# All eight query and key projections ahead of the values, over six PSUM banks, with a GpSimd copy of the keys' high part

### Which function is being tuned?

```python
logits = x @ w_gate                    # top 2 of 4 experts, softmax of the two: w
for e in range(E):
    q = x @ wq[e]
    k = x @ wk[e]
    v = x @ wv[e]
    scores = scale * (q @ k.transpose(0, 2, 1))
    scores = np.where(causal, -1000000000.0, scores)
    scores = scores - scores.max(-1, keepdims=True)
    a = np.exp(scores)
    a /= a.sum(-1, keepdims=True) + 1e-09
    ye = a @ v @ wo[e]
    ...                                # out += gate weight of e * ye
```

### What was edited?

All eight groups are projected ahead of the values, keys ahead of queries in each pair of experts. They go round six banks instead of four and two. TensorE's scores of steps 0 and 1 come after the third and the fifth of the six value tiles, and ScalarE's exponentials of these steps between the evacuations of the values. ScalarE writes the keys' high part to its own partition half only; GpSimd copies it to the other half, by a multiplication with ones.

```diff
-        PROJ = [(m, hf) for e2 in range(EP) for m in (e2, EP + e2) for hf in range(2)]
+        PROJ = [(m, hf) for e2 in range(EP) for m in (EP + e2, e2) for hf in range(2)]
         NPROJ = len(PROJ)
-        LATE = 3
-        LATE_STEP = 4
-        EARLY = NPROJ - LATE
+        NKEYS = NPROJ // 2
+        BANKS = 6
 
         def proj_bank(g):
-            return sc_ps[:, g % 4 // 2, g % 2, 0:TH] if g < EARLY else (ms_ps, yb_ps)[(g - EARLY) % 2][:, 0:TH]
+            n = g % BANKS
+            return sc_ps[:, n // 2, n % 2, 0:TH] if n < 4 else (ms_ps, yb_ps)[n - 4][:, 0:TH]
+
+        V_BEFORE = 3, 5
...
GpSimd, at the start of each batch
+            def keys_across(b, g):
+                m, hf = PROJ[g]
+                pool.wait_ge(qk_hi, b * NPROJ + g + 1)
+                ts = slice(hf * TH, (hf + 1) * TH)
+                for h in range(2):
+                    own, other = sides(h)
+                    e = m % EP * 2 + h
+                    last = pool.tensor_tensor(k_hi[other, e, ts], k_hi[own, e, ts].bitcast(F32),
+                                              ones[own, 0:1].to_broadcast([HALF, TH]), ALU.mult)
+                last.then_inc(k_both, 1)
+
             with pool.Fori(0, B) as b:
+                for g in range(NPROJ):
+                    if PROJ[g][0] >= EP:
+                        keys_across(b, g)
...
ScalarE, proj_out and walk
-                        nc.scalar.activation(k_hi[own, e, ts], proj_bank(g)[own, :], ACT.Copy)
-                        last = nc.scalar.activation(k_hi[other, e, ts], proj_bank(g)[own, :], ACT.Copy)
+                        last = nc.scalar.activation(k_hi[own, e, ts], proj_bank(g)[own, :], ACT.Copy)
...
-                for g in range(EARLY):
+                for g in range(NPROJ):
                     proj_out(b, g)
                 for tt in range(NC):
                     v_evac(b, tt)
-                exps(b, 0)
-                exps(b, 1)
-                proj_out(b, EARLY)
+                    if tt + 1 in V_BEFORE:
+                        exps(b, V_BEFORE.index(tt + 1))
...
-                    if rd == 0:
-                        proj_out(b, EARLY + 1)
                     p_out(b, rd)
                     if rd + 1 < ROUNDS:
                         exps(b, 2 * rd + 2)
-                        if rd == 0:
-                            proj_out(b, EARLY + 2)
                         exps(b, 2 * rd + 3)
...
VectorE's walk loses its late proj_out calls in the same way
...
TensorE
                 for j in range(nb):
-                    if n == LATE_STEP:
-                        pe.wait_ge(qk_lo, b * NPROJ + NPROJ - 1 + j)
...
-                if 4 <= g < EARLY:
-                    pe.wait_ge(qk_lo, b * NPROJ + g - 3)
-                if g >= EARLY + 2:
-                    pe.wait_ge(qk_lo, b * NPROJ + g - 1)
+                if g >= BANKS:
+                    pe.wait_ge(qk_lo, b * NPROJ + g - BANKS + 1)
...
-                for g in range(EARLY):
+                for g in range(NPROJ):
                     projected(b, g)
                 pe.wait_ge(o_ok, b * NC)
                 pe.wait_ge(stage_lo, NP)
-                for tt in range(NC // 2):
+                for tt in range(NC):
                     values(b, tt)
-                pe.wait_ge(qk_lo, b * NPROJ + EARLY)
-                scores(b, 0)
-                for tt in range(NC // 2, NC):
-                    values(b, tt)
-                scores(b, 1)
-                projected(b, EARLY)
+                    if tt + 1 == V_BEFORE[0]:
+                        pe.wait_ge(qk_lo, b * NPROJ + NPROJ)
+                        pe.wait_ge(k_both, b * NKEYS + NKEYS)
+                    if tt + 1 in V_BEFORE:
+                        scores(b, V_BEFORE.index(tt + 1))
                 pe.wait_ge(v_out, b * NC + NC)
...
-                    if rd == 0:
-                        projected(b, EARLY + 1)
                     turned(b, rd)
-                    if rd == 0:
-                        projected(b, EARLY + 2)
```

More of the change, by code:

```diff
@@ L246, in build @@
         qk_lo = sem("qk_lo")
+        k_both = sem("k_both")
         v_full = sem("v_full")
@@ L373, in score_width @@
             return (nk * P, 1) if nk <= WIDE else (nk * P // 2, 2)
-        PROJ = [(m, hf) for e2 in range(EP) for m in (e2, EP + e2) for hf in range(2)]
+        PROJ = [(m, hf) for e2 in range(EP) for m in (EP + e2, e2) for hf in range(2)]
         NPROJ = len(PROJ)
-        LATE = 3
-        LATE_STEP = 4
-        assert score_width(step(LATE_STEP)[2] + 1) == (TH, 2)
-        EARLY = NPROJ - LATE
+        NKEYS = NPROJ // 2
+        BANKS = 6
         def proj_bank(g):
-            return sc_ps[:, g % 4 // 2, g % 2, 0:TH] if g < EARLY else (ms_ps, yb_ps)[(g - EARLY) % 2][:, 0:TH]
+            n = g % BANKS
+            return sc_ps[:, n // 2, n % 2, 0:TH] if n < 4 else (ms_ps, yb_ps)[n - 4][:, 0:TH]
+        V_BEFORE = 3, 5
         assert KT == 3
@@ L864, in proj_out @@
                 for h in range(2):
-                    own, other = sides(h)
+                    own, _ = sides(h)
                     e = m % EP * 2 + h
```

### What did one profiled run look like?

How to read it: one execution, slowest core, us unless ns; L and a number is a source line. 1 busy time by engine, 2 the same in 40 slices (tenths; PEclk the granted TensorE clock), 3 DMA queues, 4 the chain that set the end, 5 groups by cost and what they waited for, 6 DMA issues and landing times.

```text
span 849.7 us, 18591 instructions
## 1 busy us (share of the span) xinstructions
PE 781.8 (92%) x6922; PEld 734.3 (86%) x6922; DVE 434.7 (51%) x1048; ACT 377.6 (44%) x858; POOL 134.8 (16%) x135
## 2 busy tenths in 40 slices
PE   4888888886989999998999999889999998999998
PEld 3777767765978999987989999879999997989998
DVE  6878877784547532234565223356532234575221
ACT  3777676763655412245463112545422245463111
POOL 4656665661000000000010000000000000000000
PEclk8888988997979999998899999979999998899999
DMA  6756757555000100000001000000100000000000
GB/s 162 188 122 178 171 105 207 136 98 125 2 0 2 57 11 19 10 22 1 1 1 57 19 19 4 20 1 2 56 10 11 20 19 1 1 1 2 19 19 20
DMA packets 102204, 40.77 MB, mean 48 GB/s; under 512 B 86000, under 2 KB 101488, under 8 KB 102128
## 3 DMA queue, kind: packets, MB, share of 16 engines
q1 hardware_dynamic: 101856, 38.55, 17.8%
q0 software_dynamic: 272, 1.18, 0.5%
HBM read 30.19 MB, written 9.54 MB: 47 GB/s over the span
## 4 chain that ended last, share of the span: by engine, by line
PE 72%; DVE 9%; ACT 9%; issue 7%; POOL 1%; SPq 1%; DMA 0%; ACTq 0%; DVEq 0%; POOLq 0%
PE sc_ps L1398 18%; PE tp L1516 18%; PE mx_ps L1438 8%; PE tp L1426 4%; PE mx_ps L1398 3%; PE sc_ps L1533 2%; PE sc_ps L1411 2%; PE tp L1398 2%; DVE grow L946 2%; PE sc_ps L1413 2%; DVE suf L928 2%; ACT k_hi L871 2%; PE mx_ps L1533 2%; PE y_ps L1356 1%; ACT k_hi L870 1%
## 5 line engine op out<-in xcount | busy, mean ns | idle before, releaser
L903 ACT ACTIVATE hT_hi<-sc_ps 128x256 fp32r<-128x256 f32 x144 | 55.3, 384 | 203.0 <-PE sc_ps L1398 203.0
L1398 PE MATMUL sc_ps<-aT_hi,w_hi 128*128 128x256 f32 x432 | 123.5, 286 | 0.0
L1398 PE MATMUL sc_ps<-aT_hi,w_lo 128*128 128x256 f32 x432 | 122.2, 283 | 0.0
L1398 PE MATMUL sc_ps<-aT_lo,w_hi 128*128 128x256 f32 x432 | 122.2, 283 | 0.0
L705 POOL TENSOR_TENSOR rstd<-vare,power 128x1 f32<-128x1 f32 x24 | 13.2, 549 | 562.5 <-DVE vare L1109 562.5
L1240 DVE SCALAR_TENSOR_TENSOR hT_lo<-sc_ps,hT_hi 128x256 fp32r<-128x256 f32 x144 | 60.7, 424 | 72.8 <-ACT hT_hi L903 72.1
L1516 PE MATMUL tp<-w_hi,hT_hi 128*128 128x384 f32 x288 | 97.2, 338 | 0.0
L1516 PE MATMUL tp<-w_hi,hT_lo 128*128 128x384 f32 x288 | 96.8, 336 | 0.0
L1516 PE MATMUL tp<-w_lo,hT_hi 128*128 128x384 f32 x288 | 96.7, 336 | 0.0
L1061 DVE TENSOR_REDUCE nmax<-sc_ps 128x1 f32<-128x768 f32 (+2 forms) x96 | 59.5, 620 | 59.5 <-PE sc_ps L1415 59.2
L1438 PE MATMUL mx_ps<-v_sb,pT 128*128 128x64 f32 x672 | 88.7, 287 | 0.0
(11 more groups left out here) (170 smaller groups left out, 1691.8 us busy)
## 6 DMA issues: line engine op xcount, KB each, us to landing
nat_w<-in_w SPq DMA_DIRECT2D x16, 288.0 KB, 3.1
nat_k<-in_k SPq DMA_DIRECT2D x16, 288.0 KB, 3.6
nat_r<-in_r SPq DMA_DIRECT2D x16, 288.0 KB, 3.7
vc<-in_v SPq DMA_DIRECT2D x32, 144.0 KB, 2.7
stage<-in_moe_w_ch SPq DMA_DIRECT2D x6, 768.0 KB, 5.7
x_scratch<-ystage SPq DMA_DIRECT2D x16, 288.0 KB, 3.8
out<-ost SPq DMA_DIRECT2D x24, 192.0 KB, 1.9
xs<-x_scratch SPq DMA_DIRECT2D x3, 1152.0 KB, 5.7
```

The lines of the kernel that those rows point to most:

```text
L903: nc.scalar.activation(hT_hi[:, n % FT, :], sc_ps[:, n % 4 // 2, n % 2, 0:TF], ACT.Relu).then_inc(h_hi, 1)
L1398: last = pe.matmul(o, a, c, start=(i == 0), stop=(i == len(ops) - 1), skip_group_check=True)
```

### How fast was the old version?

| | before |
|---|---|
| median of three runs | 848.85 us |
| the profiled execution's own time | 851.27 us |
| its span | 849.7 us |
| mean granted TensorE clock | 0.946 |
| TensorE matmul busy | 781.8 us (92%) |
| VectorE busy | 434.7 us (51%) |
| ScalarE busy | 377.6 us (44%) |
| GpSimd busy | 134.8 us (16%) |

### What was expected?

TensorE was taken to bound the attention stage of all four batches. Waits of 1.5 us and clock of 4.6 us gave 6.1 us a batch, 24 us in four, off 848.85 us; predicted 825.5 us, range 819 to 843 us.

### Faster or slower?

The edit saved 2.6% of the run time.

The changed kernel takes 826.06 us, the median of four runs (823.43 to 827.65), against 848.85 us before, the median of three (846.55 to 849.28); the ratio is 0.9736, with a 95% interval of 0.9695 to 0.9776. A run more than 1.5% above the fastest of the same kernel is left out of comparisons: a fourth of the kernel before, at 860.36 us, and two of one experiment, at 839.43 and 839.73 us. Measured once more beside the kernel before on another occasion it took 825.73 us (825.50 to 826.15) against 852.61 us, a ratio of 0.9685 (0.9642 to 0.9728).

A forecast was written before the change was run, and what follows sets the result against it.

The forecast's parts named there:

- The clock: Behind the shortened pause in each batch's first attention rounds: 10.8 us at clock 0.55 shrink to about 6.2 us, gaining 4.6 us.
- The shorter waits: Before step 4's scores in each batch: they start at 558.4 instead of resuming at 560.2, some 1.5 us gained.
- the one remaining pause: TensorE behind the first transposes: evacuation 0.5 us and exponential to scores 1.1 us, less step 3's short scores, about 1.5 us.
- the new small waits: TensorE early in each batch: 0.8 us added, as values are evacuated between exponentials with no projection to cover them.
- GpSimd's copies: Key copies across partition halves: 0.9 us for 384 columns, 1.8 us a group, done about 3 us before first scores.
- three chances in four: Chance that the clock stays up behind the shorter pause; if it falls, only 6 us are gained, giving 843 us.
- ScalarE's halved key copies: Half of ScalarE's key copies removed, GpSimd copies added; in each late group ScalarE took four behind the exponentials.
- 6.1 us a batch: Whole gain in each batch: some 1.5 us from waits and another 4.6 us from the clock, 24 us in four.

### Why was the prediction right?

The prediction was 825.5 us, range 819 to 843 us; measured were 826.06 us. The main cause of the gain is that TensorE no longer stands still long enough, in the first attention rounds of a batch, for its granted clock to fall. Before, it stood for 1.05 and 2.32 us (0.98 and 2.40 in the last batch), with only 0.6 us of work between, and then ran 10.8 us at a mean clock of 0.54 to 0.58; after, it stands for 1.32 us and goes on at 1.00, in each of the four batches. Between the two traces this is 18 of the 26.5 us gained in the batches.

In what follows a step is one expert and one tile of 128 queries, its scores are its score matmuls, and a round has two steps. The long pause lay in the middle of the scores of step 4, at the start of the second round.

- **The clock was said to give back 4.6 us a batch.** From the end of the long pause to the first score matmul of the fourth round the kernel before took 11.0, 11.2, 11.1 and 10.8 us, after about 0.35 us of step 4's scores that it had done ahead of the pause; the changed kernel takes 6.83 us each time for both parts. That makes 4.3 to 4.7 us a batch, 18 us in four. The cause was shown by putting a pause back: with four ScalarE copies that nobody reads, which lengthened it from 1.32 to 3.32 us, the changed kernel took 847.42 us, with the clock at 0.58 to 0.87 behind it in every batch. Of that loss of 21 us the pauses' own length is 8 us.
- **The shorter waits were said to give 1.5 us a batch.** This term was mis-sized: they gave 2.3, 1.8, 2.4 and 1.9 us in the four batches. In the third, for example, it is 28.76 us before from the batch's start to the end of the long pause, less the 0.35 us of scores done ahead of it, and 26.02 us after. The forecast put the one remaining pause at 1.5 us, though its own terms (evacuation 0.5, exponential to scores 1.1) less the short scores, which take 0.4 us in the trace before, make 1.2 us; it is 1.32 us. It put the new small waits at 0.8 us; they are 0.56 us. Another 0.5 us in the third batch is no effect of the change that is known: a pause inside the first projections, which no semaphore explains, was 1.70 us before and 1.16 us after, while in the second batch it was 1.34 and 1.42 us.
- **GpSimd's copies were said to take 0.9 us and to be done about 3 us early.** They take 0.82 us and are done 3.3 us early. The Trainium skill, page "GPSIMD Engine Reference", section "2.1 Instruction dispatch", gives a two-input elementwise operation about 2.5 cycles an element; by the clock of 1.2 GHz that the same page states, 384 elements are an estimate of 0.80 us, and the trace agrees with 0.823 us.
- **The clock was given three chances in four to stay up.** It did, in every batch of the trace. This was the step that could have missed by 18 us, and what lay behind it was only that the batch's start has pauses of about 2 us in all without a fall. That ground was thinner than it looked, and luck had a part: with two such extra copies in place of four, a single pause of 2.33 us in place of the 1.32 us already brought the mean clock over the next 10.8 us to 0.68 in one batch and 0.84 in the other three, for 836.0 us in all. The Trainium skill, page "TensorE: Matmul & The Clock Gate", section "What's actually happening", says that the throttled state is the default and that activity releases it; here, behind a pause of 3.32 us, the trace shows 0.50 for the first 7.5 us, with TensorE fully busy, and 1.00 from 10.8 us on.
- **ScalarE's halved key copies are not needed for the gain.** With the eight groups ahead and all copies on ScalarE, the kernel took 827.08 us, at the same ratio to the kernel before (0.9737 against 0.9736). The other half of the change by itself does most of it too: with GpSimd's copies and the three groups still late the pauses were 0.26 and 1.74 us, and the kernel took 825.35 us in an execution in which the clock stayed up in all four batches. Measured side by side with the changed kernel it took 830.04 us (827.80 to 834.70) against 825.73 us (825.50 to 826.15), and its trace of that occasion has one fall. Each half of the change shortens the pauses; the order does it by enough that the clock stayed up in all twelve batches traced with it, whoever made the copies.

That the median lies within 0.6 us of the forecast is closer than the working deserves. Its terms, 6.1 us a batch from 848.85 us, make about 824.5 us and not 825.5. The traces show 6.6 us a batch: 18.1 us of clock and 8.3 us of waits, or 26.5 of the 27.8 us between the two spans (849.7 and 821.9 us). The rest lies in the recurrence ahead of the batches, which ended 1.5 us earlier, at 210.2 instead of 211.7 us, without any change to it. The difference of the medians is 22.8 us on the first occasion and 26.9 us on the second, a spread wider than the error of the forecast.

### What carries over to other kernels?

A pause of the engine that sets the time can cost more than its length: here 3.4 us of waiting cost about another 4.5 us, as TensorE ran at half clock behind it. Look at the granted clock, and at the number of matmuls, in the windows behind each pause of over 1 us, and not at the busy share, which stays full. Where a pause cannot be taken away, shortening it may be enough; but one near the edge gives a time that differs from run to run: with pauses of 0.26 and 1.74 us the kernel took 827.80 to 834.70 us, with one of 1.32 us 825.50 to 826.15 us. Aim well below.

### What did the runs show of the hardware?

- The fall does not follow from the length of a pause alone. A pause of 3.32 us, put by extra ScalarE copies where the changed kernel has its 1.32 us, was followed by a mean clock of 0.68, 0.58, 0.87 and 0.59 over 10.8 us in the four batches of one execution, so the same pause cost 1.3 to 4.3 us of clock. In the first of them, and in two of the four batches with a pause of 2.33 us, the first score matmul still took 0.44 to 0.46 us, as at full clock, where it takes 0.63 to 0.69 us once the clock is down. So the fall can come after the pause is over. Windows of the second batch of that kernel, where the clock was down from the pause's end, and one of its third batch, from 3 us behind the pause:

```profile
400.50:404.00 3.50, 3.50 (x15) 3.19 (x16) 1.16 (x2) 0.48 (x3) 0.00 (x0) 0.50 0.00 0
404.00:408.00 4.00, 4.00 (x19) 4.00 (x19) 2.02 (x9) 1.85 (x6) 0.00 (x0) 0.50 0.00 0
408.00:411.30 3.30, 3.30 (x25) 2.99 (x24) 2.15 (x6) 1.29 (x3) 0.00 (x0) 0.76 0.00 0
411.30:415.00 3.70, 3.70 (x35) 3.56 (x34) 2.04 (x5) 2.24 (x9) 0.00 (x0) 1.00 0.00 0
...
563.32:571.12 7.80, 7.80 (x71) 7.50 (x69) 6.32 (x20) 4.81 (x13) 0.00 (x0) 1.00 0.00 0
```

  The clock is at half of full (1.2 instead of 2.4 GHz) and back at 1.00 by the second batch's last row, but already within 3 us in the third batch; a mean such as 0.58 or 0.87 over 10.8 us is a mixture of the two levels.
- Pauses of 1.32 us at this place were followed by no fall in twelve batches traced, and single ones of 2.33 and 3.32 us by a fall in four of four each. Two pauses of 0.26 and 1.74 us (0.35 and 1.77 in the fourth batch), with 0.6 us of scores between them, were followed by a fall in one of eight batches. What decides in which batch it comes, and where between 1.32 and 2.33 us a single pause begins to bring it, stays open.
